# Output transposes and logits of a tile, placed one step later, behind the next product with V

## The edit

`turn_output(n)` moves from step `2n+4` (even, behind the transposes of the probabilities) to step `2n+5` (odd, directly behind `weigh(n+1)`), except for the last two tiles, which stay. VectorE's `keep_output(n)` moves from step `2n+5` to `2n+6`. The waits follow: `take_bits` waits for one stored tile less, a turned output waits for the bits of its own step too, and ScalarE's copy of a tile's output into `xt` waits, at every third tile, for the output transpose of the tile before.

```diff
+        def turned_back_at(n):
+
+            return 2 * n + 5 if n < OUT_ALL - 2 else 2 * n + 4
...
             def copy_ot(n):
                 act.wait_ge(pv_done, n + 1)
+                if n and n % LT == 0:
+                    act.wait_ge(x_written, n)
                 act.activation(xt[:, n % LT], ox[:, 0:P], ACT.Copy).then_inc(ot_copied, 1)
...
             def step(w):
-                if w % 2 and w >= 5:
-                    keep_output((w - 5) // 2)
+                for n in range(OUT_ALL):
+                    if w == turned_back_at(n) + 1:
+                        keep_output(n)
...
-                if TILES * (pair - 1) + 2 * h > 0:
-                    pe.wait_ge(x_stored, TILES * (pair - 1) + 2 * h)
+                if TILES * (pair - 1) + 2 * h > 1:
+                    pe.wait_ge(x_stored, TILES * (pair - 1) + 2 * h - 1)
...
-            bits_before = [2 + sum(1 for w in range(2 * n + 4) if bits_step(w)) for n in range(OUT_ALL)]
+            bits_before = [2 + sum(1 for w in range(turned_back_at(n) + 1) if bits_step(w)) for n in range(OUT_ALL)]
...
                     if 3 <= w < UNIT_ALL + 3:
                         weigh((w - 3) // 2)
-                elif w >= 4:
-                    turn_output((w - 4) // 2)
+                for n in range(OUT_ALL):
+                    if w == turned_back_at(n):
+                        turn_output(n)
```

## The computation

```python
mask = q_bucket[:, :, :, None] == k_bucket[:, :, None, :]
scores = scale * np.matmul(q, k.transpose(0, 1, 3, 2))
scores = np.where(mask, scores, -1000000000.0)
scores = scores - np.max(scores, axis=-1, keepdims=True)
attn = np.exp(scores)
attn = attn / (np.sum(attn, axis=-1, keepdims=True) + 1e-09)
out = np.matmul(attn, v)
...
x = np.ascontiguousarray(attn_out.transpose(0, 2, 1, 3)).reshape(B * S, H * D)
logits = x @ phi
```

## Baseline

| what | value |
|---|---|
| device time, median of 3 runs (lowest, highest) | 458.27 us (457.21, 462.55) |
| span of the profiled execution | 456.4 us |
| TensorE matmul, busy | 443.9 us (97%) |
| TensorE weight load, busy | 356.4 us (78%) |
| ScalarE, busy | 353.0 us (77%) |
| VectorE, busy | 341.9 us (75%) |
| GpSimd, busy | 162.2 us (36%) |
| share of TensorE in the chain that ended last | 91% |
| from 20 to 250 us (attention): TensorE, VectorE, ScalarE busy, of 230 us | 229.6, 167.2, 184.9 us |
| granted TensorE clock in that stretch | 1.00 |
| 48 output transposes, line 1032, busy | 13.2 us |
| 96 instructions of the logit products, line 1028, busy | 12.8 us |

### Profiler output for the unedited kernel

One profiled execution on the slowest core, in us unless ns is written; L12 is line 12 of the kernel. 1 busy time (PEld: TensorE's weight loads), 2 busy tenths in 40 slices (PEclk: granted clock), 3 DMA queues, 4 the chain that ended last, 5 costly groups with the idle time before them and its releaser, 6 DMA issues.

```text
span 456.4 us, 9725 instructions
## 1 busy us (share of the span) xinstructions
PE 443.9 (97%) x3491; PEld 356.4 (78%) x3491; DVE 341.9 (75%) x780; ACT 353.0 (77%) x677; POOL 162.2 (36%) x230
## 2 busy tenths in 40 slices
PE   8999999999999999999999999889999999999996
PEld 7788888898888888988988534355788888888885
DVE  4777677767867776777776576379999899979991
ACT  7787888878878888788776154188999999999961
POOL 4242551633515525245000010025455455535530
PEclk9999999999999999999999999989999999999999
DMA  8228329175283471842954999930000200020002
GB/s 310 74 56 307 101 46 348 38 231 182 47 316 83 120 274 40 278 141 48 394 226 162 378 422 421 419 157 0 2 0 1 93 1 2 0 93 0 1 1 92
DMA packets 23743, 67.37 MB, mean 148 GB/s; under 512 B 2704, under 2 KB 11792, under 8 KB 18576
## 3 DMA queue, kind: packets, MB, share of 16 engines
q1 hardware_dynamic: 23472, 66.60, 41.1%
q10 hardware_dynamic: 224, 0.16, 0.1%
HBM read 58.09 MB, written 3.15 MB: 134 GB/s over the span
## 4 chain that ended last, share of the span: by engine, by line
PE 91%; DMA 4%; DVE 2%; ACT 1%; issue 1%; SPq 0%; POOL 0%; DVEq 0%; ACTq 0%; POOLq 0%
PE b L1010 15%; PE b L995 14%; PE b L1200 10%; PE b L1201 10%; PE b L1202 10%; PE b L982 9%; PE b L983 7%; DMA ring_b<-in_w 4%; PE b L1118 3%; PE b L965 3%; PE b L1187 2%; PE b L1028 2%; PE b L1052 1%; PE b L1032 1%; PE b L1226 1%
## 5 line engine op out<-in xcount | busy, mean ns | idle before, releaser
L753 DVE TENSOR_REDUCE st<-b 128x1 f32<-128x768 f32 x96 | 91.4, 952 | 57.9 <-PE b L983 57.9
L465 POOL TENSOR_TENSOR uu<-uu,sq 128x256 f32<-128x256 f32 x94 | 70.8, 776 | 103.2 <-ACT uu L602 103.2
L508 ACT ACTIVATE probs<-b,st 128x768 f32<-128x768 f32 x96 | 95.0, 989 | 11.1 <-DVE st L756 7.9
L519 ACT ACTIVATE pt<-b 128x512 f32<-128x512 f32 x96 | 56.9, 592 | 36.2 <-PE b L995 36.2
L995 PE MATMUL b<-const,probs 128*128 128x128 f32 x576 | 78.8, 273 | 0.0
L1200 PE MATMUL b<-woh,gh 128*128 128x512 f32 x192 | 76.0, 396 | 0.0
L1201 PE MATMUL b<-wol,gh 128*128 128x512 f32 x192 | 75.2, 392 | 0.0
L982 PE MATMUL b<-kt,qt 96*128 96x384 f32 x192 | 74.1, 386 | 0.8 <-ACT probs L508 0.5
L995 PEld LDWEIGHTS b<-const,probs 128*128 128x128 f32 x576 | 66.6, 141 | 5.5 <-DVE pt L765 0.3
L426 POOL TENSOR_TENSOR kt<-raw,kt 64x256 fp32r<-64x256 f32 x48 | 33.8, 728 | 99.2 <-ACT kt L478 99.2
L983 PE MATMUL b<-kt,qt 128*128 128x384 f32 x192 | 65.3, 340 | 0.0
(11 more groups left out here) (132 smaller groups left out, 780.1 us busy)
## 6 DMA issues: line engine op xcount, KB each, us to landing
ring<-in_w SPq DMA_DIRECT2D x16, 1024.0 KB, 9.2
ring_b<-in_w SPq DMA_DIRECT2D x9, 1024.0 KB, 8.1
raw<-in_k SPq DMA_DIRECT2D x16, 384.0 KB, 4.3
raw<-in_q SPq DMA_DIRECT2D x16, 384.0 KB, 4.3
ring_n<-in_w SPq DMA_DIRECT2D x4, 1024.0 KB, 11.4
wo_raw<-in_w_out SPq DMA_DIRECT2D x4, 1024.0 KB, 9.6
win<-in_w_in SPq DMA_DIRECT2D x4, 1024.0 KB, 12.1
ring_x<-in_w SPq DMA_DIRECT2D x3, 1024.0 KB, 9.7
```

The costliest lines, as they stand in the source:

```text
L465: ins = pool.tensor_tensor(uu[:, r, cols], uu[:, r, cols], sq[:, r, cols], ALU.mult)
L508: act.activation(probs[:, h].rearrange("p (a n) -> p a n", a=2), score[h][:, :].rearrange("p (a n) -> p a n", a=2)[:, :, 0:HALF], ACT.Exp, ...
L519: act.activation(pt[:, n % 2, h, 0:PT_A], turned(u)[:, 0:PT_A], ACT.Copy).then_inc(pt_a, 1)
L753: dve.tensor_reduce(neg, score[h][:, :].rearrange("p (a n) -> p a n", a=2)[:, :, 0:HALF], AX.XY, ALU.max, negate=True).then_inc(max_done, 1)
```

## A guess before measuring

TensorE was taken to bound the kernel; junctions at 0, +1 us for meeting ScalarE's copy and no bits wait in most steps summed to +1 us, about 459 us. It predicted 459.2 us, 8 times in 10 between 456.0 and 463.0.

## Timing with the edit

The kernel now needs 0.83% more time.

The changed kernel takes 462.03 us (median of 4 runs, 461.03 to 463.52). The kernel before took 457.76 us beside it. The ratio is 1.0083, with a 95% interval of 1.0055 to 1.0111: 2.5 to 5.1 us slower, with 3.8 us as the middle. The two medians differ by 4.3 us; the larger samples of the kernel before that were taken with the experiments have medians of 458.2 to 458.5 us, 3.5 to 3.8 us under the changed kernel. The profiled execution has a span of 460.3 us, against 456.4 us before; the granted clock is 0.995 in both.

A forecast was written before the change was run, and what follows sets the result against it.

The forecast's parts named there:

- TensorE is the bound and hardly waits: From 20 to 250 us TensorE is busy for 229.6 of 230 us and hardly waits for another engine.
- the loss lies in ScalarE's copy, met sooner by TensorE: Even step: TensorE comes 0.11 us earlier to ScalarE's copy of transposed probabilities, losing 0.02 us a tile, 46 times: +1 us.
- the junctions around the product with V cancel: Behind the product with V the output transpose meets the scores' 0.17 us gap: 0, within 0.05 us a tile, 2 us in all.
- VectorE's later scaling doesn't matter: VectorE's scaling of x falls into an idle stretch, a gain for VectorE, which isn't the bound; no size given.
- the bits come in time: Bits are staged at 151.32, wanted by the transpose at 151.49: 0.17 us of slack, no wait in most of 14 steps.
- The forecast way to the slow side: Bits late in all 14 steps by 0.7 us each, 10 us, so 468 us; slower by over 2%: chance 0.03.

## Review

### Why the prediction was right, and which term was too small

The main cause of the measured 3.8 us (2.5 to 5.1) is a wait of 0.10 us in most odd steps. There TensorE's transposes of the probabilities wait for ScalarE's 0.60 us copy of the previous ones out of PSUM. The output transpose, 0.11 us of TensorE, had stood in the even step between the two and covered the end of that copy. Taken away, it left a hole: the odd step's part up to the product with V grew from 1.56 to 1.66 us. It did so for 39 of the 46 moved tiles, 3.9 us. Three results show it:

- With ScalarE copying only two of its four blocks in the even steps (the output is then not the attention's), the changed kernel is back at 457.7 us, and the kernel before stays at 458.2 us.
- One transpose added as a filler to each even step is free in the changed kernel (462.4 us). A second one makes it 466.7 us.
- The first filler already costs its price in the kernel before (462.6 us).

The prediction was +1 us, 459.2 us; measured were 462.0 us, inside its 456.0 to 463.0 but near the upper end. The mechanism of its loss was right and its price far too low; the range covered that.

Step by step:

- **That TensorE is the bound and hardly waits: right for the kernel before.** A transpose more in each of 46 even steps made that kernel 4.3 us longer, 0.09 us each. Only in 7 steps with hash bits did TensorE wait some 0.1 us for VectorE's scaling of x.
- **That the loss lies in ScalarE's copy, met sooner by TensorE: the right mechanism, with a size five times too small.** The prediction put it at 0.02 us a tile, +1 us. It took the 0.11 us between the copy's end (148.23) and the next load (148.34) for slack that would be used up just then. They were the hand-over: after the change they are again 0.11 us (150.22 to 150.33). A slack shows in what the waiting engine could have done instead, not in the distance to the event it waits for. In the kernel before, the last score load had ended at 148.25, so the next load was already 0.09 us behind it. That stayed hidden, since the load still ran ahead of its own matmul, which started at 148.41, the usual 0.18 us behind the last score product. So no slack was left, and 0.11 us less work in front came out almost whole, as 0.10 us.
- **That the junctions around the product with V cancel: nearly right.** The 0.17 us ahead of the first load behind the product with V went to the output transpose unchanged. But TensorE gains a little there: from that load to the odd step's scores it takes 1.43 us in place of 1.47, -0.04 us a tile. With the copy halved, so that the wait is gone, a stretch of 41 tiles takes 203.5 us against 204.8 us before, -0.03 us a tile.
- **That VectorE's later scaling doesn't matter: right.** Made alone, in the steps without hash bits, it gave 458.4 us, a ratio of 1.0002.
- **That the bits come in time: right for the size, not quite for the fact.** Behind the product with V of a step with hash bits, the load that the change moved there stood idle for 0.23 us instead of 0.17, 0.06 us in 13 steps, 0.8 us. With nothing moved in those steps the kernel still took 460.7 us. The forecast way to the slow side, 0.7 us in each, didn't happen.
- **What the prediction didn't see: a wait that the change takes away.** In the kernel before, the product of the hash bits waited for VectorE's scaling of the tile just turned back: its load stood 0.24 us idle in place of 0.17 and started 0.11 us after the scaling's end (149.11 to 149.22). After the change it waits for one stored tile less, and in these 7 steps the odd step's part stays as long as it was (2.44 us before, 2.45 after). That this wait is the one removed is read from the traces, not tested alone. Two runs fit: with the copy halved this part stays at 2.44 us in the kernel before and falls to 2.35 us in the changed one.
- **The sum.** 39 times 0.10 are 3.9 us, and 46 times -0.04 are -1.8 us. With 0.8 us for the bits and about 0.04 us more in each of 15 tiles with logit products, 0.6 us, it comes to 3.5 us, beside 3.8 measured. The last term is an estimate from the timeline of one such tile; with only those tiles moved the 41 tiles took 1.7 us more, 0.13 us for each of the 13 moved.

On the hand-over of 0.11 us the Trainium skill agrees: its page "Perfetto Trace Analysis", section "Per-engine timelines", has the semaphore's propagation begin where a ScalarE instruction's profiled end is, and lie outside the profile; the 0.11 us here are what this trace shows between that end and the load. The 0.17 us at both sides of the product with V, whose tiles are 64 columns wide, go with the Trainium skill's page "TensorEngine Tiling (Array Packing)", "Key Properties", which says that a change of tiling mode drains the engine. The traces agree in the place of the gap, with 0.17 us; no run took the change of mode away.

What stays open: whether the time that attention takes less once the wait is gone reaches the end. From the first to the last product with V it is 230.4 us with the copy halved and 229.2 us with useful work (each tile's own logit products) as the filler, against 231.1 us before. The intervals of the whole kernel, 0.2% to either side, hold both that and zero.

### What to carry to other kernels

Before an instruction is moved out of a full engine's stream, ask what its time covered. Work that stands between an engine's write of a buffer and its next write of the same buffer also covers another engine's copy out of it; here removing 0.11 us of such work gave a wait of 0.10 us. Count the slack as the time at which the waiting engine could have gone on by itself, less the copy's end and its hand-over. To test such a wait, put a filler of known price into the hole: if it is free, the wait is there, and a second one that costs its price bounds its length. Ask too which waits of other instructions the new order loosens: here 7 steps lost nothing, since one went away as the other came.

### What the runs showed of the hardware

- From the end of ScalarE's copy to TensorE's weight load that waits for it took 0.11 us, in the kernel before and after (148.23 to 148.34, 150.22 to 150.33). The profile calls such an idle stretch "issue", not a wait for ScalarE, so the list of waits didn't name the cause.
- The gap ahead of the first load behind the 64-column products was 0.17 us, whichever instruction came next: scores, transpose or logit products (0.23 us where the load waited for the hash bits).
- A 128x128 transpose added to TensorE's full stream cost 0.11 us in a plain tile, the spacing of its loads (0.65 us for six), and 0.09 us on average (4.3 us in 46), as 7 of the 46 fell into a wait.
